# Two more token tiles of the second up projection by seven block products

### Which function is being tuned?

```python
def _moe_ref(x, w_in, w_out, a, b):      # w_in 512 x 2048, w_out 2048 x 512
    h = x @ w_in
    g = (a[0] + a[1]*h + a[2]*h*h + a[3]*h*h*h) / (1.0 + np.abs(b[0])*np.abs(h) + np.abs(b[1])*h*h + 1e-6)
    return g @ w_out

def _moe2_ref(x, w_in, w_out, g_ln):     # w_in 512 x 1024, w_out 1024 x 512
    h = x @ w_in
    e = np.exp(h - np.max(h, axis=-1, keepdims=True))
    sm = e / (np.sum(e, axis=-1, keepdims=True) + 1e-09)
    solu = h * sm
    mu = np.mean(solu, axis=-1, keepdims=True)
    var = np.mean((solu - mu) ** 2, axis=-1, keepdims=True)
    return ((solu - mu) / np.sqrt(var + 1e-06) * g_ln) @ w_out
```

### Which lines change?

Tiles 2 and 3 are made by seven block products as well. The weight blocks are loaded into the place of first feed forward weights that are used up, so that the token sums of that pair and the weight sums are made by GpSimd from the last hidden tile's projection on, beside the gates of the last groups. The low parts of the weight sums go from VectorE to GpSimd. ScalarE's, VectorE's and TensorE's orders at the seam are new. The diff, cut to its core (the parts follow as constants and buffers, SyncE, GpSimd, ScalarE, VectorE, TensorE):

```diff
--- before.py
+++ after.py
-FIRST_MIXED = 2
+FIRST_MIXED = 1
+PLAIN = 2 * FIRST_MIXED
...
-    BLOCK_OF = {"11": "2", "12": "1", "22": "3", "21": "4"}
-    block_raw = {q: at(f"block_raw{q}", [P, KH, CH], F32, MIX_HI[j]) for q, j in BLOCK_OF.items()}
+    MIX_RAW = {"1": B_LO + 4 * KB, "2": B_LO + 8 * KB, "3": B_LO + 12 * KB, "4": B_LO + 16 * KB}
+    BLOCK_OF = {"12": "1", "11": "2", "22": "3", "21": "4"}
...
-    mix_raw = {j: at(f"mix_raw{j}", [P, KH, CH], F32, o) for j, o in MIX_LO.items()}
+    mix_raw = {j: at(f"mix_raw{j}", [P, KH, CH], F32, o) for j, o in MIX_RAW.items()}
+    block_raw = {q: mix_raw[j] for q, j in BLOCK_OF.items()}
...
+        def load_block(q):
+            freed = {"12": 4, "11": 6, "22": 8, "21": 10}[q]
+            sp.wait_ge(down_done, (CHUNKS - 1) * FT + freed)
+            sp.dma_start(block_raw[q][:], w2_in[:, BLOCK_AT[q]:BLOCK_AT[q] + KH]).then_inc(block_loaded[q], 16)
+
+        BLOCK_LOADED_AT = {10: "12", 12: "11", 14: "22", 15: "21"}
         for s in range(FT):
...
+            if s in BLOCK_LOADED_AT:
+                load_block(BLOCK_LOADED_AT[s])
-        sp.wait_ge(gate_lo_ready, N_GROUPS)
-        for q in ("11", "12", "21"):
-            load_block(q)
-        sp.wait_ge(down_done, (CHUNKS - 1) * FT + 14)
-        load_block("22")
...
+        def mix_low(n, j):
+
+            pool.wait_ge(mixed_hi, n)
+            pool.wait_ge(down_done, CHUNKS * FT - (2 if j in ("1", "3") else 0))
+            pool.tensor_tensor(mix_lo[j][:], mix_raw[j][:], mix_hi[j][:].bitcast(F32), ALU.subtract).then_inc(mixed_lo, 1)
...
             elif p == FIRST_MIXED + 1:
-                pool.wait_ge(up_ready, KH)
+                pool.wait_ge(up_ready, PLAIN)
             else:
-                pool.wait_ge(down_done, CHUNKS * FT)
+                pool.wait_ge(down_done, (CHUNKS - 1) * FT + 4)
...
-        token_sums(2)
-        for j in ("1", "3", "2", "4"):
+        token_sums(FIRST_MIXED)
+        for j in ("3", "1", "2", "4"):
             mix(j)
-        token_sums(3)
+        for n, j in enumerate(("1", "3", "2", "4")):
+            mix_low(n + 1, j)
+        token_sums(FIRST_MIXED + 1)
...
+            else:
+                act.wait_ge(mixed_lo, (1, 3)[t])
             act.activation(turn_hi[t % 2][:], banks(4, 2), ACT.Copy).then_inc(turn_hi_ready, 1)
...
-            act.wait_ge(mixed, max(2, MIXED_ORDER.index(j) + 1))
+            act.wait_ge(mixed, {"3": 1, "1": 2, "2": 3, "4": 4}[j])
+            if j == "3":
+                act.wait_ge(down_done, CHUNKS * FT - 2)
+            else:
+                act.wait_ge(gate_lo_ready, N_GROUPS)
             act.activation(mix_hi[j][:], mix_raw[j][:], ACT.Copy).then_inc(mixed_hi, 1)
...
-        whole_tile(0)
+        sums_high(1)
+        mix_high("1")
+        solu_exp(0)
+        mix_high("3")
+        solu_square(0)
+        mix_high("2")
+        solu_root(0)
+        mix_high("4")
         mid_out(CHUNKS - 1)
         turn_high(0)
-        whole_tile(1)
-        sums_high(FIRST_MIXED)
+        solu_exp(1)
+        copy_first(1)
+        solu_square(1)
+        solu_root(1)
+        sums_high(2)
+        scale_out(0)
+        copy_fifth(1)
         turn_high(1)
...
+            if t < 2:
+                dve.wait_ge(mixed_lo, (2, 4)[t])
...
-        def mix_low(n, j):
-
-            dve.wait_ge(mixed_hi, n)
-            dve.wait_ge(mixed, {"1": 1, "3": 3, "2": 4, "4": 4}[j])
-            dve.tensor_tensor(mix_lo[j][:], mix_raw[j][:], mix_hi[j][:].bitcast(F32), ALU.subtract).then_inc(mixed_lo, 1)
...
         solu_max(0)
+        token_low(1)
         whole_tile(0)
+        sums_low(1)
         solu_max(1)
         turn_low(0)
         whole_tile(1)
+        tile_c11(1)
         token_low(2)
-        solu_max(2)
-        turn_low(1)
-        whole_tile(2)
         sums_low(2)
-        solu_max(3)
-        turn_low(2)
-        whole_tile(3)
-        mix_low(1, "1")
-        mix_low(3, "2")
...
+        tile_u2(1)
+        turn_low(1)
+        tile_c12(1)
+        tile_u3(1)
+        tile_c22(1)
+        tile_c21(1)
...
         up_half(1, 1)
         turn(0)
-        for t in range(2 * FIRST_MIXED - 2):
-            up_half(t + 2, 0)
-            up_half(t + 2, 1)
-            turn(t + 1)
-            down2(t)
-        products_first(FIRST_MIXED)
-        turn(2 * FIRST_MIXED - 1)
-        down2(2 * FIRST_MIXED - 2)
-        products_both(FIRST_MIXED)
-        products_last(FIRST_MIXED)
-        down2(2 * FIRST_MIXED - 1)
+        products_first(1)
+        down2(0)
+        products_both(1)
+        turn(1)
+        products_last(1)
+        down2(1)
```

More of the change, by code:

```diff
@@ L403, in _ @@
                 sp.dma_start(g_row[:], g_ln).then_inc(g_loaded, 16)
-        def load_block(q):
-            sp.dma_start(block_raw[q][:], w2_in[:, BLOCK_AT[q]:BLOCK_AT[q] + KH]).then_inc(block_loaded[q], 16)
-        sp.wait_ge(gate_lo_ready, N_GROUPS)
-        for q in ("11", "12", "21"):
-            load_block(q)
-        sp.wait_ge(down_done, (CHUNKS - 1) * FT + 14)
-        load_block("22")
+            if s in BLOCK_LOADED_AT:
+                load_block(BLOCK_LOADED_AT[s])
         for t in range(TT - 1):
@@ L505, in mix @@
         def mix(j):
-            n, a, b, op = {"1": (1, "12", "11", ALU.subtract), "3": (2, "22", "12", ALU.subtract),
+            n, a, b, op = {"3": (1, "22", "12", ALU.subtract), "1": (2, "12", "11", ALU.subtract),
                            "2": (3, "3", "11", ALU.add), "4": (4, "21", "2", ALU.subtract)}[j]
-            if j == "1":
-                pool.wait_ge(down_done, CHUNKS * FT)
             for q in (a, b):
-                if q in block_raw:
+                if q in BLOCK_OF:
                     pool.wait_ge(block_loaded[q], 16)
-                else:
-                    pool.wait_ge(mixed, n - 1)
-            in0, in1 = ((block_raw if q in block_raw else mix_raw)[q][:] for q in (a, b))
+            if n > 1:
+                pool.wait_ge(mixed, n - 1)
+            in0, in1 = ((block_raw if q in BLOCK_OF else mix_raw)[q][:] for q in (a, b))
             pool.tensor_tensor(mix_raw[j][:], in0, in1, op).then_inc(mixed, 1)
+        def mix_low(n, j):
+            pool.wait_ge(mixed_hi, n)
+            pool.wait_ge(down_done, CHUNKS * FT - (2 if j in ("1", "3") else 0))
+            pool.tensor_tensor(mix_lo[j][:], mix_raw[j][:], mix_hi[j][:].bitcast(F32), ALU.subtract).then_inc(mixed_lo, 1)
         def token(p, second, k):
@@ L530, in token_sums @@
             elif p == FIRST_MIXED + 1:
-                pool.wait_ge(up_ready, KH)
+                pool.wait_ge(up_ready, PLAIN)
             else:
-                pool.wait_ge(down_done, CHUNKS * FT)
-            s1, s2, s3, s4 = (sums_raw[p % 2][:, i].rearrange("p (k t) -> p k t", k=KH) for i in range(4))
+                pool.wait_ge(down_done, (CHUNKS - 1) * FT + 4)
+            s1, s2, s3, s4 = (sums_raw[(p - FIRST_MIXED) % 2][:, i].rearrange("p (k t) -> p k t", k=KH) for i in range(4))
             pool.tensor_tensor(s1, token(p, 1, 0), token(p, 1, KH), ALU.add).then_inc(sums_ready, 1)
@@ L718, in mid_out, with plain_high @@
                 act.activation(tok_raw[:, k, c * CH:(c + 1) * CH], banks(4 + k, 1), ACT.Copy).then_inc(mid_raw, 1)
-        def plain_high(half):
-            ts = slice(half * 2 * P, (half + 1) * 2 * P)
+        def plain_high():
             act.wait_ge(mid_raw, KT)
-            act.activation(tok_hi[:, :, ts], tok_raw[:, :, ts], ACT.Copy).then_inc(plain_hi, 1)
+            act.activation(tok_hi[:, :, 0:PLAIN * P], tok_raw[:, :, 0:PLAIN * P], ACT.Copy).then_inc(plain_hi, 1)
         def token_high(p):
@@ L753, in _ @@
                     split_in_high(LATE_IN // 2 + j)
-            if c == 1 and j in (2, 4):
-                plain_high(j // 2 - 1)
+            if c == 1 and j == 2:
+                plain_high()
             if (c, j) in SECOND_HI_AT:
@@ L763, in solu_exp @@
             act.wait_ge(max_ready, t + 1)
-            if t < 2 * FIRST_MIXED:
+            if t < PLAIN:
                 src, scale = banks(2 * (t % 2), 2), 1.0
@@ L799, in scale_out @@
             act.activation(out_sb[t % 2][:], banks(6 + t % 2, 1), ACT.Copy, scale=stat[t % 4][:, 11:12]).then_inc(y_copied, 1)
-        MIXED_ORDER = ("1", "3", "2", "4")
         def mix_high(j):
-            act.wait_ge(mixed, max(2, MIXED_ORDER.index(j) + 1))
+            act.wait_ge(mixed, {"3": 1, "1": 2, "2": 3, "4": 4}[j])
[3 more added lines that the diff above has]
+                act.wait_ge(gate_lo_ready, N_GROUPS)
             act.activation(mix_hi[j][:], mix_raw[j][:], ACT.Copy).then_inc(mixed_hi, 1)
@@ L813, in sums_high @@
             elif p == FIRST_MIXED + 1:
-                act.wait_ge(up_ready, KH)
-            act.activation(sums_hi[p % 2][:], sums_raw[p % 2][:], ACT.Copy).then_inc(sums_hi_ready, 1)
+                act.wait_ge(up_ready, PLAIN)
+            act.activation(sums_hi[(p - FIRST_MIXED) % 2][:], sums_raw[(p - FIRST_MIXED) % 2][:], ACT.Copy).then_inc(sums_hi_ready, 1)
```

(64 more changed lines are left out.)

### What did one profiled run look like?

How to read it: one execution, slowest core, us unless ns; L and a number is a source line. 1 busy time by engine, 2 the same in 40 slices (tenths; PEclk the granted TensorE clock), 3 DMA queues, 4 the chain that set the end, 5 groups by cost and what they waited for, 6 DMA issues and landing times.

```text
span 471.0 us, 7456 instructions
## 1 busy us (share of the span) xinstructions
PE 462.9 (98%) x2734; PEld 379.4 (81%) x2734; DVE 397.5 (84%) x728; ACT 287.3 (61%) x500; POOL 92.1 (20%) x159
## 2 busy tenths in 40 slices
PE   7899999999999999999999999999999999999997
PEld 5677778778888888888888888888888888888887
DVE  6999988999999979898989899999588889675770
ACT  6999997756666566455555655554445645654451
POOL 5989950000000000000000000000193043010100
PEclk9999999999999999999999999999999999999999
DMA  8999865000000000000023433330500000011011
GB/s 304 351 353 329 313 235 182 1 0 1 0 1 0 0 1 1 1 0 0 2 89 94 152 92 91 111 106 29 180 0 24 22 24 24 0 46 45 1 45 47
DMA packets 13719, 38.79 MB, mean 82 GB/s; under 512 B 1776, under 2 KB 4464, under 8 KB 12528
## 3 DMA queue, kind: packets, MB, share of 16 engines
q1 hardware_dynamic: 11808, 32.45, 19.2%
q0 software_dynamic: 1296, 5.24, 3.8%
q10 hardware_dynamic: 576, 0.60, 0.4%
HBM read 35.13 MB, written 3.15 MB: 81 GB/s over the span
## 4 chain that ended last, share of the span: by engine, by line
PE 90%; DVE 6%; ACT 2%; DMA 1%; issue 0%; SPq 0%; DVEq 0%
PE ps L1572 8%; PE ps L1571 8%; PE ps L1570 8%; PE ps L1500 8%; PE ps L1502 8%; PE ps L1501 8%; PE ps L1635 4%; PE ps L1637 4%; PE ps L1463 4%; PE ps L1636 4%; PE ps L1426 4%; PE ps L1444 3%; PE ps L1645 3%; PE ps L1643 3%; PE ps L1644 3%; PE ps L1617 2%
## 5 line engine op out<-in xcount | busy, mean ns | idle before, releaser
L1500 PE MATMUL ps<-tok_hi,bank_a_hi 128*128 128x512 f32 x192 | 75.3, 392 | 0.8 <-DVE poly L1117 0.6
L1570 PE MATMUL ps<-gate_hi,bank_b_hi 128*128 128x512 f32 x192 | 74.8, 389 | 0.2 <-issue 0.2
L1502 PE MATMUL ps<-tok_hi,bank_a_lo 128*128 128x512 f32 x192 | 74.8, 389 | 0.0
L1501 PE MATMUL ps<-tok_lo,bank_a_hi 128*128 128x512 f32 x192 | 74.7, 389 | 0.0
L1571 PE MATMUL ps<-gate_lo,bank_b_hi 128*128 128x512 f32 x192 | 74.7, 389 | 0.0
L1572 PE MATMUL ps<-gate_hi,bank_b_lo 128*128 128x512 f32 x192 | 74.7, 389 | 0.0
L657 ACT ACTIVATE quad<-ps 128x1024 f32<-128x1024 f32 x23 | 23.7, 1029 | 51.2 <-DVE rest L1131 51.2
L582 ACT ACTIVATE probs<-negs,small 128x256 f32<-128x256 f32 (+1 forms) x96 | 45.9, 483 | 0.7 <-DVE small L953 0.4
L487 POOL TENSOR_SCALAR probs<-probs,small 128x256 f32<-128x256 f32 (+1 forms) x96 | 43.8, 472 | 9.4 <-DVE small L964 9.4
L1500 PEld LDWEIGHTS ps<-tok_hi,bank_a_hi 128*128 128x128 f32 x192 | 36.0, 188 | 9.3 <-DVE poly L1117 1.4
L660 ACT ACTIVATE absh<-ps,small 128x1024 f32<-128x1024 f32 x23 | 25.6, 1114 | 29.1 <-PE ps L1572 29.1
(11 more groups left out here) (175 smaller groups left out, 1013.3 us busy)
## 6 DMA issues: line engine op xcount, KB each, us to landing
v_sb<-in_v_win SPq DMA_DIRECT2D x8, 704.0 KB, 6.1
bank_a_raw<-in_w_in SPq DMA_DIRECT2D x4, 1024.0 KB, 8.3
bank_b_raw<-in_w_out SPq DMA_DIRECT2D x4, 1024.0 KB, 8.2
out_dram<-out_sb SPq DMA_DIRECT2D x11, 256.0 KB, 2.0
q_sb<-in_q_t SPq DMA_DIRECT2D x14, 192.0 KB, 4.6
k_sb<-in_k_win SPq DMA_DIRECT2D x7, 384.0 KB, 7.0
k_sb<-in_k_win SPq DMA_DIRECT2D x7, 320.0 KB, 5.1
bank_a_raw<-in_w_in SPq DMA_DIRECT2D x8, 256.0 KB, 2.7
```

Of the source, the lines that this page charges most:

```text
L1500: pe.matmul(banks(bank, 1), bank_a_hi[:, f, ws], x_hi, start=(k == 0), stop=False)
L1501: pe.matmul(banks(bank, 1), bank_a_hi[:, f, ws], x_lo, start=False, stop=False)
L1502: mm = pe.matmul(banks(bank, 1), bank_a_lo[:, f, ws], x_hi, start=False, stop=(k == KT - 1))
L1570: pe.matmul(banks(4 + k, 1), bank_b_hi[:, f, ws], g_hi, start=first, stop=False)
```

### How fast was the old version?

| what | us |
|---|---|
| kernel before, median of three | 474.09 |
| profiled execution, its time | 472.8 |
| its span | 471.0 |
| TensorE matmul busy in the span | 462.9 (98%) |
| VectorE busy | 397.5 (84%) |
| ScalarE busy | 287.3 (61%) |
| GpSimd busy | 92.1 (20%) |
| high part of one weight sum on ScalarE (L806) | 1.05 |
| weight sums on GpSimd (L517), the shortest of four | 2.39 |
| low part of one weight sum on VectorE (L1285) | 1.22 |

### What happened to the run time?

New time over old: 1.0185, so slower.

| kernel | median us | against the kernel before, with its 95% interval |
|---|---|---|
| before | 473.38 (472.75 to 474.27, 6 runs) | |
| changed | 482.38 (480.72 to 484.26, 6 runs) | 1.0185 (1.0165 to 1.0204) |

What follows compares the result with a forecast made beforehand. TensorE was taken to bound the kernel, without a wait from 290 us on. 474.1 - 1.4 (matmuls saved) + 5.5 (late last downs) + 2 (wait before transposes) = 480.2, shaded to 479.5 us; 472.6 to 483.5 in 8 of 10 cases.

Steps and rivals of the forecast that it cites:

- the forecast's own sum: Whole kernel: 474.1 - 1.4 + 5.5 + 2 = 480.2 us, before shading to 479.5 us.
- The saving, 6 matmuls or 1.4 us: TensorE, pair of tiles: 42 matmuls by seven products instead of 48, at 0.227 us each, saves 1.4 us.
- VectorE loses 9 us to GpSimd's 13: Last gates: four token sums (3.5 us) and four weight sums (9.6 us) cost VectorE perhaps 9 us of 13.
- The last downs were to begin 5.5 us late: TensorE's last downs: the late last gate, less the slack, makes them start about 5.5 us late.
- a slack of 3.3: Last gate's low part: ready at 330.6 us, wanted by TensorE at 333.9 us, so 3.3 us spare.
- ScalarE's two high parts and VectorE's chain add 2 us before the transposes: Behind the last downs: two high parts (2 x 1.05 us) and a longer VectorE chain delay freeing banks, 2 us more waiting.
- the first pair's products were to run without a wait: TensorE, after the first transposes: the first pair's products run without a wait, as those of later pairs do.
- The shading from 480.2 to 479.5 us: Whole kernel: the sum of 480.2 us lowered to 479.5 us, as operations may interleave better.
- The strongest way to be wrong: Last gates: GpSimd's sums fall mostly beside idle or PSUM-reading VectorE operations, 3.3 us slack holds, only saved matmuls count: 472.7 us.

### Why was the prediction right: the mechanism, and the sizes of its terms?

The kernel took 482.4 us where 479.5 had been forecast, slower than the kernel before as said and inside the range of 472.6 to 483.5. The main cause is the one named: GpSimd's sums stand in the way of VectorE's operations with two SBUF inputs while VectorE makes the last gates that TensorE waits for. Doing the same sums while VectorE reads PSUM (with the weight blocks loaded earlier for it) brought 482.4 us down to 476.5, and cutting the weight sums to one column, with all else kept, to 476.1.

The kernel called repaired here is the changed one with that and with two orders altered: ScalarE makes two of the weight sums' high parts at other times, and VectorE makes the low operand of the first down projection of the second feed forward earlier. It took 472.6 us. With the sums alone put beside VectorE's operations with two SBUF inputs, in the same groups, it took 478.0. The table has the kernels that the argument rests on; the second column of times starts at VectorE's first operation of the gate group before the last, in a profiled execution, and leaves out a spread of about 1.1 us that arises earlier.

| kernel | median us | from that operation to the end, us |
|---|---|---|
| before | 473.4 | 160.3 |
| changed | 482.4 | 168.1 |
| changed, sums moved beside reads of PSUM | 476.5 | 162.3 |
| changed, the two orders altered | 477.8 | 165.2 |
| changed, low parts of the weight sums back on VectorE | 479.3 | 166.1 |
| repaired | 472.6 | 158.9 |

So the seam accounts for 7.9 us of the 9.0 (168.1 - 160.3, from unrounded times); the forecast's own sum was 6.1 us (480.2 - 474.1). Step by step, by positions in the profiled executions, the changed kernel is held against the repaired one, which has its matmuls in its order and no waits; their last two groups begin at the same moment (311.88 and 311.92 us).

- The saving, 6 matmuls or 1.4 us: right. The repaired kernel ends 1.37 us earlier than the kernel before, counted from the same operation.
- VectorE loses 9 us to GpSimd's 13: it lost 7.8 us. GpSimd's own work was rather 12.5 us, since the four token sums take 3.0 us undisturbed and not 3.5. The last downs were to begin 5.5 us late, from 9 us and a slack of 3.3 (which makes 5.7): they began 4.7 us late (339.72 against 335.05).
- ScalarE's two high parts and VectorE's chain add 2 us before the transposes: they added 2.5 us (7.2 late in all, 350.56 against 343.37). ScalarE made the high parts of two weight sums before it freed the banks that the transposes write.
- Then the first pair's products were to run without a wait. This step failed. The first down projection of the second feed forward, which stands behind the first of these products, came 9.3 us late (356.37 against 347.03), 2.2 us more than the transposes. In one profiled execution TensorE waited 2.0 us there; in the other it ran the products at the lower clock, 0.43 us a matmul in place of 0.23, and waited 0.4 us, with the same end. What it waited for is the projection's low operand. VectorE made it only behind two small operations that took 2.0 and 2.1 us beside GpSimd's low parts (0.2 us each undisturbed), and behind two more of 1.2 us. Altering the two orders gave 2.9 us by itself (4.6 in the medians), a part of it ahead of the transposes. Moving the low parts back to VectorE gave 2.0 us by itself (3.1 in the medians), so that part of the change was a loss.
- The shading from 480.2 to 479.5 us for operations that interleave better had no ground: VectorE once stood behind three GpSimd operations in a row, 1.9 us.
- Not in the forecast at all: behind its waits TensorE ran some eight matmuls at the lower clock. In the profiled executions of the changed kernel that hid behind VectorE: with the waits filled by repeated matmuls the time from the same operation to the end stayed at 168.2 us. Six of eleven executions of the changed kernel took 0.4 to 2.4 us more than the longest of nine filled ones (481.84 us), and what cost that in them is open.

The strongest way to be wrong, the sums falling beside reads of PSUM and the slack of 3.3 us holding, at 472.7 us, is what the repaired kernel does: 472.6 us. The forecast had it come from the sums' place alone; it took the two orders as well.

### What carries over to other kernels?

Work handed to an idle engine is not free where its operations and those of the engine that sets the pace can't run at once: look at which operations of the busy engine have two SBUF inputs, and let the other engine start on the semaphore of the one before a stretch of PSUM reads. Compare the saving (1.4 us here) with the slack it may use up (3.3 us) before adding 12.5 us of work beside it. And once a chain is late, read the orders of the engines behind it again, since what lay in slack before comes to lie on the path.

### What did the runs show of the hardware?

- A VectorE operation on two SBUF operands and a GpSimd operation on SBUF don't run at once: 128x1024 against 128x1024, VectorE's 1.23 us became 3.3 to 3.5 us and GpSimd's 2.39 us up to 3.38. A VectorE operation on one element per partition, with two or three SBUF operands, waited as long, 2.0 and 2.1 us; the one between them, with one such operand, took 0.16 us beside the same work. An operand from PSUM removes the conflict (1.21 and 1.28 us beside a running weight sum). The Trainium skill, "SBUF — State Buffer", "Who interferes with whom", calls it an exclusive lock that whoever starts first holds for the whole instruction. The traces agree: where GpSimd's sum of 2.39 us began 0.02 us ahead of a VectorE operation, it kept its 2.39 us, and VectorE's took 3.46 in place of 1.23.
- Who waits does not always come next: GpSimd did three sums of 0.74 us back to back while VectorE waited, and only then did the two alternate.
- A GpSimd operation with one input (`tensor_scalar`, 128x1024) cost VectorE 0.8 us where the sum with two inputs cost 2.2 us. No run changed the number of inputs alone.
- The clock did not follow from the length of a wait. Behind one of 1.9 us eight matmuls started 0.43 us apart, the lower of its two levels. Behind waits of 2.0 us at one and the same place they did so in one kernel (the weight sums cut to one column), and kept 0.23 us in two others (the changed one, and the one with GpSimd's sums moved). Where no wait for VectorE followed, the stretch cost 1.6 us (125.2 against 123.6 us from there to the end). The kernel with the sums moved, profiled at 475.0 us and a mean granted clock of 1.000, took 476.5, 476.5 and 477.6 us at 0.996 in its other executions, which fits, though none of those was profiled.
